# Attention followed by two MLPs on one core: the w3 products of a step in one run, both scores ahead of the turns

### Which function is being tuned?

```
# attention: 4 batches x 8 heads, 576 positions, 64 wide
q_d, k_d, v_d = q, k, v averaged over groups of 4 positions
out_d     = softmax(q_d k_d^T / 8) v_d                    # pooled part, repeated 4 times
out_local = softmax(where(|i - j| < 4, q k^T / 8, -1e9)) v # local part
x = out_up + out_local, as 2304 tokens x 512
x = ((x @ w1) * (x @ w2)) @ w3 @ w_out                     # 512 -> 1024 -> 1024 -> 512
h = x @ w_in;  out = (h * sigmoid(h)) @ w_out2             # 512 -> 2048 -> 512
```

### What does the change do?

One semaphore for both scores becomes two. From step 4 to 14 the local scores of the next pair move to the head of the step, ahead of the pooled ones; the turns follow, then the twelve matmuls of w3 in one run, then the weighted values. VectorE takes the filled bank in the step after (behind its take of the local sums), the four token sums stand in steps 11 to 14, one each, and the filler is issued as matmuls of up to four blocks instead of as transposes of one. The second half of w_out is loaded one step later.

```diff
--- before.py
+++ after.py
@@ -170,7 +170,8 @@
         consts = sem("consts")
         blank, small = sem("blank"), sem("small")
 
-        scored, p_turned, summed_d, summed_l = sem("scored"), sem("p_turned"), sem("summed_d"), sem("summed_l")
+        scored_l, scored_d, p_turned, summed_d, summed_l = (
+            sem("scored_l"), sem("scored_d"), sem("p_turned"), sem("summed_d"), sem("summed_l"))
 
         exp_d, exp_l, pt_ready, od_ready = sem("exp_d"), sem("exp_l"), sem("pt_ready"), sem("od_ready")
 
@@ -213,12 +214,10 @@
 
 
         SUMS = (8, 12)
-        TOKENS = {14: (0,), 15: (1, 2, 3)}
-
-
-        FILL = {1: (30, 4, 2), 2: (6, 6, 2), 3: (6, 6, 2)}
-        EXTRA = {8: ("weights", 0), 10: ("tokens", 0), 11: ("weights", 1), 12: ("tokens", 1), 13: ("tokens", 2),
-                 14: ("tokens", 3)}
+        TOKENS = {11: (0,), 12: (1,), 13: (2,), 14: (3,)}
+
+
+        FILL = {1: (15, 2, 1), 2: (3, 3, 1), 3: (3, 3, 1)}
 
         def halves_of(s):
 
@@ -266,7 +265,8 @@
         @block.sync
         def _(sp):
             def load_qk(s):
-                after(sp, scored, 2 * (s - 2))
+                after(sp, scored_l, s - 2)
+                after(sp, pooled, s - 2)
                 sp.dma_start(qk_at(s).rearrange("p c s -> p (c s)"), qk_in[s, :, :]).then_inc(qk_here[s % 3], 16)
 
             def load_vg(s):
@@ -320,7 +320,7 @@
                     load_vg(t + 1)
                 if t >= FOLD - 2:
                     load_w3(t - FOLD + 2)
-                if t == 1:
+                if t == 2:
                     load_w_out(1)
                 if t > 0 and t + 3 < PAIRS:
                     load_qk(t + 3)
@@ -543,7 +543,8 @@
                     first_weights_high(1)
                     copy_pt()
                     copy_ptd()
-                    act.wait_ge(scored, 2 * PAIRS)
+                    act.wait_ge(scored_l, PAIRS)
+                    act.wait_ge(scored_d, PAIRS)
                     act.wait_ge(pooled, PAIRS)
                     tokens_high(0, 0)
                     w3_high(HALVES - 2)
@@ -745,14 +746,14 @@
             def pool_pair(s):
 
                 dve.wait_ge(qk_here[s % 3], 16 * (s // 3) + 16)
-                after(dve, scored, 2 * (s - 1))
+                after(dve, scored_d, s - 1)
                 nc.vector.tensor_reduce(qkd[:, s % 2, :, :].rearrange("p c t -> p (c t)"),
                                         qk_at(s).rearrange("p c (t f) -> p (c t) f", f=POOL),
                                         AX.X, ALU.add).then_inc(pooled, 1)
 
             def mask_local(s):
                 u = s % 2
-                dve.wait_ge(scored, 2 * s + 1)
+                dve.wait_ge(scored_l, s + 1)
                 after(dve, exp_l, s)
                 after(dve, exp_s, s)
                 if s == 0:
@@ -771,7 +772,7 @@
 
             def max_down(s):
                 u = s % 2
-                dve.wait_ge(scored, 2 * s + 2)
+                dve.wait_ge(scored_d, s + 1)
                 nc.vector.tensor_reduce(lowd[:, u, :].rearrange("p (g h) -> p h g", h=2),
                                         ps[0:PD, pD:pD + 2, 0:2 * SD].rearrange("p h (g k) -> p h g k", g=2),
                                         AX.X, ALU.max).then_inc(maxd, 1)
@@ -812,6 +813,9 @@
                     take_local(s - 2)
                 elif s == 0:
                     pool_pair(1)
+                for q in halves_of(s - 1) if 0 < s < PAIRS else ():
+                    if q % 2 == 1:
+                        take_w3o(q // 2)
                 max_down(s)
                 for n in W_OUT.get(s - 1, ()):
                     dve.wait_ge(r3_hi, n + 1)
@@ -826,9 +830,8 @@
                 if s < PAIRS - 1:
                     mask_local(s + 1)
                     min_local(s + 1)
-                for q in halves_of(s):
-                    if q % 2 == 1:
-                        take_w3o(q // 2)
+                if s == PAIRS - 1:
+                    take_w3o(MT - 3)
                 totals_down(s)
 
             pool_pair(0)
@@ -1119,8 +1122,11 @@
 
             def warm(n):
 
-                for _ in range(n):
-                    nc.tensor.transpose(ps[:, pW, 0:P], ident[:, :], ident[:, :])
+                while n > 0:
+                    m = min(n, BANK // P)
+                    nc.tensor.matmul(ps[:, pW, 0:m * P].rearrange("p (m c) -> p m c", m=m), ident[:, :],
+                                     ident[:, None, :].broadcast_to([P, m, P]), start=True, stop=True)
+                    n -= m
 
             def scores_local(s):
                 pe.wait_ge(qk_here[s % 3], 16 * (s // 3) + 16)
@@ -1134,7 +1140,7 @@
                                                  qk_at(s)[rows, 0, QS[j]:QS[j] + BW],
                                                  qk_at(s)[rows, 1, KS[j]:KS[j] + BW],
                                                  start=True, stop=True)
-                e.then_inc(scored, 1)
+                e.then_inc(scored_l, 1)
 
             def step(s):
                 u, w = s % 2, (s - 1) % 2
@@ -1148,7 +1154,7 @@
                             e = nc.tensor.matmul(ps[0:PD, pD + h, g * SD:(g + 1) * SD],
                                                  qkd[rows, u, 0, g * PD:(g + 1) * PD], qkd[rows, u, 1, :],
                                                  start=True, stop=True)
-                    e.then_inc(scored, 1)
+                    e.then_inc(scored_d, 1)
 
                 def turn_down():
                     pe.wait_ge(norm_d, s)
@@ -1194,12 +1200,11 @@
 
                 qs = halves_of(s)
                 if s == PAIRS:
-                    for part in range(2):
+                    for part in range(3):
                         multiply(qs[0], part)
                     turn_local()
                     turn_down()
-                    for part in range(2, 4):
-                        multiply(qs[0], part)
+                    multiply(qs[0], 3)
                     for part in range(2):
                         multiply(qs[1], part)
                     weighted_local()
@@ -1211,26 +1216,26 @@
                             multiply(q, part)
                     return
 
+                soon = s >= FOLD and s + 1 < PAIRS
+                if soon:
+                    scores_local(s + 1)
                 warm(FILL[s][0] if s in FILL else 0)
                 scores_down()
-                for part in range(2):
-                    for q in qs:
-                        multiply(q, part)
                 if s > 0:
                     turn_local()
                     warm(FILL[s][1] if s in FILL else 0)
                     turn_down()
                     warm(FILL[s][2] if s in FILL else 0)
-                for part in range(2, 4):
-                    for q in qs:
+                for q in qs:
+                    for part in range(4):
                         multiply(q, part)
-                if s + 1 < PAIRS:
+                if s + 1 < PAIRS and not soon:
                     scores_local(s + 1)
                 if s > 0:
                     weighted_local()
                     weighted_down()
 
-            warm(9)
+            warm(4)
             scores_local(0)
             for s in range(PAIRS + 1):
                 step(s)
```

### Where does the old version spend its time?

The page is one execution under the profiler, slowest core; times in us unless marked ns, Lnnn a source line. Parts: engine busy times, 40 slices in busy tenths (PEclk is TensorE's granted clock), DMA queues, the critical chain, the costliest instruction groups (busy, mean ns, idle before and its releaser), DMA issues.

```text
span 803.3 us, 13951 instructions
## 1 busy us (share of the span) xinstructions
PE 783.5 (98%) x5433; PEld 702.0 (87%) x5433; DVE 587.7 (73%) x939; ACT 347.6 (43%) x791; POOL 272.7 (34%) x305
## 2 busy tenths in 40 slices
PE   7899998999999999999999999999999999999998
PEld 6677776899998999999999888898889888988987
DVE  7887788776678676677778676779677679756644
ACT  6788886422443324332264233254233344433321
POOL 7878985522331331332213221114132113212100
PEclk9899999999999999999999999999999999999999
DMA  9757731111011011011122211223121122312102
GB/s 323 245 184 242 242 125 53 54 53 52 28 53 51 29 53 53 27 53 52 48 84 75 84 53 53 78 80 131 56 101 54 53 79 76 134 53 94 39 1 78
DMA packets 23040, 69.83 MB, mean 87 GB/s; under 512 B 2496, under 2 KB 2496, under 8 KB 22976
## 3 DMA queue, kind: packets, MB, share of 16 engines
q1 hardware_dynamic: 22976, 68.95, 25.5%
HBM read 64.23 MB, written 4.72 MB: 86 GB/s over the span
## 4 chain that ended last, share of the span: by engine, by line
PE 90%; DVE 5%; ACT 3%; issue 1%; DMA 0%; DVEq 0%; ACTq 0%
PE ps L1035 44%; PE ps L1093 25%; PE ps L1064 13%; PE ps L1115 5%; ACT prob L510 1%; DVE sc L761 1%; DVE low L769 1%; PE ps L1133 1%; PE ps L1167 1%; PE ps L1177 1%; PE ps L1190 1%; DVE tr L712 1%; PE ps L1159 1%; DVE qkd L749 0%; PE ps L1148 0%
## 5 line engine op out<-in xcount | busy, mean ns | idle before, releaser
L1035 PE MATMUL ps<-xb,wa 128*128 128x384 f32 x2016 | 404.9, 338 | 0.4 <-DVE mu L863 0.2
L1035 PEld LDWEIGHTS ps<-xb,wa 128*128 128x128 f32 x2016 | 355.1, 188 | 22.4 <-DVE mu L863 1.4
L381 POOL TENSOR_TENSOR rw<-rw 128x256 f32<-128x256 f32 x192 | 170.2, 907 | 448.8 <-DMA rw<-in_sets 336.7
L863 DVE TENSOR_TENSOR mu<-ps,mu 128x384 f32<-128x384 f32 x132 | 73.2, 554 | 123.5 <-PE ps L1035 123.2
L1064 PE MATMUL ps<-g,r 128*128 128x512 f32 (+1 forms) x576 | 124.9, 338 | 2.1 <-issue 2.1
L612 ACT ACTIVATE a<-a 128x384 f32<-128x384 f32 x72 | 37.9, 526 | 187.3 <-DVE a L863 187.3
L1093 PE MATMUL ps<-w2h_even,g 128*128 128x512 f32 x432 | 113.2, 394 | 0.0
L1093 PE MATMUL ps<-w2h_odd,g 128*128 128x512 f32 x432 | 112.5, 393 | 0.0
L718 DVE TENSOR_TENSOR wa<-rw,wa 128x1024 fp32r<-128x1024 f32 x96 | 107.0, 1115 | 3.5 <-ACT wa L447 3.4
L1064 PEld LDWEIGHTS ps<-g,r 128*128 128x128 f32 x576 | 97.7, 188 | 10.6 <-issue 2.6
L1093 PEld LDWEIGHTS ps<-w2h_odd,g 128*128 128x128 f32 x432 | 79.9, 188 | 11.9
(11 more groups left out here) (78 smaller groups left out, 705.2 us busy)
## 6 DMA issues: line engine op xcount, KB each, us to landing
rw<-in_sets SPq DMA_DIRECT2D x48, 512.0 KB, 3.5
w2r<-in_w_out SPq DMA_DIRECT2D x24, 512.0 KB, 3.5
qk<-in_qk SPq DMA_DIRECT2D x16, 576.0 KB, 6.6
vg<-in_vg SPq DMA_DIRECT2D x16, 336.0 KB, 4.9
vw<-in_vw SPq DMA_DIRECT2D x16, 320.0 KB, 3.1
out<-osb SPq DMA_DIRECT2D x18, 256.0 KB, 2.5
wn<-in_w SPq DMA_DIRECT2D x16, 256.0 KB, 4.6
raw<-in_w_out SPq DMA_DIRECT2D x2, 1024.0 KB, 12.7
```

What stands on the lines that cost most here:

```text
L381: nc.gpsimd.tensor_tensor(blocks[:, o, :], blocks[:, a, :], blocks[:, b, :], op).then_inc(done, 1)
L863: nc.vector.tensor_tensor(o, half_bank(k, i), term, ALU.add).then_inc(sum_ready, 1)
L1035: e = nc.tensor.matmul(ps[:, (k + i) % 2, 0:TH], wa[:, k % 2, l, A_SLOT[i], a * P:(a + 1) * P], xb[:, i, r, a, :], start=(i in (0, 1, 4) a ...
```

### How long did it take before?

| | before |
|---|---|
| median of the runs | 804.48 us |
| the profiled execution's own time | 805.16 us |
| its span | 803.3 us |
| TensorE matmul busy | 783.5 us (98%) |
| VectorE busy | 587.7 us (73%) |
| ScalarE busy | 347.6 us (43%) |
| GpSimd busy | 272.7 us (34%) |
| products of w3 @ w_out (L1115) | x192, 53.4 us busy |
| mean granted TensorE clock | 0.994 |
| granted clock from 28 to 44 us, and 124 to 132 us | 0.78 to 0.79 |

### Did it help?

The kernel needs nearly the same time, 0.35% less.

The changed kernel takes 801.47 us (median of 7 runs, 801.0 to 802.59) against 804.48 us (7 runs, 803.36 to 804.9). The ratio is 0.9965, 95% interval 0.9954 to 0.9976: 3.0 us faster. The profiled executions' spans are 799.2 and 803.3 us, 4.1 us apart, so the pair of traces shows one more us than the medians do.

What follows compares the result with a forecast made beforehand. TensorE was taken to bound the kernel nearly everywhere, with all changes in the attention stage. The terms summed as 804.5 - 2 + 1 - 4.6 + 3.5 - 3 = 799.4 us, range 794 to 804.5.

Steps and rivals of the forecast that it cites:

- the cost of the token sums: Steps 11 to 14: 1.6 us more each makes VectorE's step 7.4 to 8.0 against TensorE's 6.8; charged 3.5 us.
- the start: TensorE's 2.75 us stop at 29.7 us and lower clock until 39 us, about 6 us; half a chance, so 3 us gain.
- the end of step 15: Stage's end: spreading three token sums removes TensorE's 3.3 us wait and slow products behind it; about 4.6 us back.
- the waits of every second step: Steady steps: TensorE's 0.43 us waits for VectorE to empty the folded bank go; five short ones give about 2 us back.
- the earlier turns: Turns come about 0.8 us sooner after the weighted values and need VectorE's local sum; charged 0.1 us a step, 1 us.
- the stop near 30 us: TensorE's unexplained 2.75 us stop at 29.7 us; fewer filler instructions and later w_out load may move it, half a chance.
- DMA saturated: At the start, during TensorE's stop at 29.7 us and its lower clock until 39 us, DMA was taken as saturated.
- The forecast's way to the other side: VectorE paces steps 11 to 14, costing 6 us; clock falls, 3 us more; stop stays: 808 us; slower given 0.12.

### Why was the prediction right, and which steps of it missed?

The forecast was 799.4 us with a range of 794 to 804.5; the kernel takes 801.47 us. The direction is right and the gain is 3.0 us where 5.1 were forecast. Three of its terms hold, two are mis-sized and one loss is missing. That the total misses by only 2.1 us is partly luck: the cost of the token sums was taken 2.0 us too high, while a loss of 2.2 us was left out and the start was put 1.45 us too high.

**The main cause.** VectorE's emptying of the bank that gathers w3 @ w_out no longer stands in front of TensorE's products. Before, these waits were 5.6 us: 0.43 us in every second step (0.62 in the first) and 3.30 us at the end of step 15, with a granted clock of 0.61 over the four us behind it. In the changed kernel no product waits for it. The wait of step 15 is the one that counts: from pair 14's pooled weighted values to the first MLP product the traces took 19.62 us and then 16.87, which is 2.75 of the 4.03 us between them. Two parts of the change remove it, and they overlap. The new order alone, which leaves more time between the last product into a bank and the first of the next, has the ratio 0.9965, the same as the whole; spreading the token sums alone has 0.9978. Added to the new order the spread sums gain 1.48 us at the end (18.35 us, then 16.87) and cost 1.34 us in steps 11 to 14. So the order is sufficient for the measured gain, but not necessary: the changed kernel with the old order put back took 800.15 us, ratio 0.9942, although its products still waited 3.2 us for the bank in shorter pieces.

**The forecast had the waits of every second step give 2 us back and the earlier turns cost 1 us: right in the difference.** From pair 3 to pair 10 the trace is 1.19 us shorter; with the new order alone it is 1.03 us shorter from pair 3 to pair 14. A step without a wait grew from 6.80 to 6.88 us; the turns start right behind the take of the local sum, at 57.30 us with the take ending at 57.15.

**It had the end of step 15 give 4.6 us: right by itself (4.96 us from pair 14 to pair 15), but 2.2 us of it was given back, which the sum left out.** This is the step that failed. (The two rows that the 4.6 us were read from, a wait of 3.3 and six products of 2.18 in place of 1.6 us, add to 3.9; the rest was not shown.) Behind step 15 stands a phase in which VectorE splits the last quarters of w3, the first weights and the tokens. Before, TensorE came to it so late that it waited for none of them; now it stands 1.02 and 0.70 us for the last two splits of w3, and the stretch to the first MLP product takes 9.94 us instead of 7.73. The profile names the first of these waits "issue", but the split of w3 ends at 128.90 us and the products begin at 129.00. With two token splits moved behind those of w3 the stretch took 8.27 us, so VectorE's order of work sets 1.67 of the 2.21 us. VectorE itself had stood 2.46 us ahead of these splits, until 118.49 us, for ScalarE's copy of the bank.

**It had the four token sums cost 3.5 us in steps 11 to 14: mis-sized, it is 1.34 to 1.46.** (1.34 us against the same kernel with the old sums, 1.46 against the kernel before.) The prediction charged VectorE 5.8 us for a step (6.4 with the bank) and 1.6 for the sum, 7.4 to 8.0 us. It took 7.1 to 7.3, from one take of the local sum to the next. The sums were sized right, at 1.34 to 1.93 us; what was too long is the rest. Its rows before do add up to 5.7 and 6.4 us, but they overlap: in the step from 98.25 to 105.53 us the next row starts 1.85 us after the sum, and all else fills 5.43 us. Where the sum is one of 1.34 us, the bank is emptied too, and the step is as long. The Trainium skill, "SBUF — State Buffer", section "SBUF: two separate sides", says that VectorE and GpSimd contend for a shared pair of ports, also when VectorE's operation has two inputs in SBUF and GpSimd's reads SBUF; by that rule, the same VectorE operation is longer under GpSimd's work, and the trace agrees: the split of w3 took 0.68 us with GpSimd idle and 1.82 us beside GpSimd's sums of weights.

**It gave the stop near 30 us a worth of 6 us and a chance of a half, 3 us: the traces differ by 1.55 us.** The forecast hoped that fewer filler instructions and the later load of w_out would move a stop of TensorE that the profile names only "issue". The stop did leave its place: in all four traces with the old filler and load it stands ahead of the last two weighted local values of pair 2, for 1.77 to 2.75 us, and in none of the six with the new. With the old order that shows: pair 3 comes at 38.12 and 38.16 us with the new filler and load, and at 42.53 and 39.14 with the old. What the forecast did not see is what the new order puts there instead. In step 4 VectorE is late (its mask of pair 4 starts at 31.20 us, its take at 33.13, while TensorE is through with the step before at 30.7), and local scores and turns, which wait for these, now come ahead of all products. TensorE stood 1.54 us for the mask and then 0.72 us, "issue" again, and ran at a granted clock of 0.77 and 0.81 in the eight us from 32 us on. So with the new order pair 3 comes at 40.98 us with the new filler and load and at 41.06 with the old. With the scores alone put back behind the products of step 4 TensorE stood 2.12 us before the turns instead, and the kernel took 802.66 us. In the old order six products fill that time, and the granted clock stays at 1.00. The forecast also called DMA saturated during the stop. It was not: DMA's share was 0.66 from 28 to 32 us, and 0.98 and 0.99 in the two traces that have the old order and no stop.

**The forecast's way to the other side** (VectorE paces steps 11 to 14 for 6 us, the clock falls in the gaps, the stop stays: 808 us) did not come: VectorE did pace these steps, at 7.1 to 7.3 us, but the gaps were 0.28 to 0.92 us and the clock stayed at 1.00 in them.

**What stays open.** How much of the gain lies in the start. The same instructions came to pair 3 at 40.98, 43.36 and 43.63 us in three executions, so the 1.55 us there are within the scatter; the ratios, with intervals of 0.2 to 0.35%, don't tell the changed kernel from the one with old filler and load, nor quite from the one with the old order. There the evidence is the stretches of the traces, compared from one recurring instruction to the next. Filler and load were only changed together, so which of them moves the stop isn't shown. What the stop is has no experiment either, but the traces point to TensorE's own instructions (last section).

### What carries over to other kernels?

When an order of work is changed to give one buffer more slack, look in the steps where the other engines are latest, not in the steady one, for what now stands first in the queue: the steady step gained 0.1 us here, and by the end of step 4 the new order was 2.9 us behind the old one, of which 1.8 us came back in the next two steps. A wait taken out ahead of a phase that another engine paces is worth only the slack of that phase (4.96 us became 2.75); read that engine's last finish against the first need of it before the gain is counted. Two cures for one wait do not simply add: the spread token sums alone gave 1.8 us, the new order alone 2.8 us, the two together, without the rest of the change, 2.3 us (ratio 0.9971).

### What did the runs show of the hardware that was not expected?

The same wait does not always bring the low clock. Before the products of step 16 TensorE stood 2.04 us with the new order alone, and nine matmuls behind it took 2.31 us; with the changed kernel's old token sums it stood 2.02 us at the same instruction, and they took 3.85 us, at a granted clock of 0.57 over the next four us. That is 1.5 us of difference between two executions with an equal wait. A stop of 2.21 us near 30 us (token sums alone) left the clock at 1.00, one of 2.75 us (before) brought it to 0.59.

The Trainium skill, "TensorE: Matmul & The Clock Gate", section "What's actually happening", says that the same kernel measures different numbers of slow matmuls at its start from run to run. By that rule, part of the spread between runs of one kernel is the clock. The traces here agree, though in a stretch after a stop and not at the start: three executions with the same instructions up to there (the changed kernel, with its old token sums, with its tail reordered) had a granted clock of 0.81, 0.50 and 0.50 from 36 to 40 us.

The stops named "issue" near 30 us are not random in place. In all seven traces that have one, it comes after TensorE's 472nd matmul (the records show 471 or 472), whatever the program has there: with the old filler that is in the weighted values of pair 2, with the new one, which is fewer matmuls, in the local scores of step 4. And TensorE goes on 1.3 to 1.6 us after a packet of 16 KB on the DMA queue that the profile calls "instruction" has landed. In the kernel before it landed at 30.95 us and TensorE went on at 32.42; in the changed kernel these were 32.18 and 33.75. The 0.57 us stop at 66 us in the trace with the local scores of step 4 put back ends 1.3 us after such a packet too. This queue moved 43 packets in the whole execution, one for about 250 of TensorE's matmuls and weight loads. So the likely reading is that TensorE waited for its next instructions, and that the order which runs through many short matmuls early comes to that place before they are there: the three traces without a stop came to it at 36.7 us or later, with the packet landed by 33.4. No run varied this by itself.
